# Scan chain of an attention and expert kernel in three instructions per step, with ScalarE and VectorE work reordered

### Which function is being tuned?

```python
# attention: q, k, v, a_re, a_im are 4 x 8 x 768 x 48
mag = np.sqrt(a_re * a_re + a_im * a_im)
scale = np.minimum(mag, 0.999) / (mag + 1e-06)
a_re_n, a_im_n = (a_re * scale, a_im * scale)
for t in range(S):
    new_re = ar * S_re - ai * S_im
    new_im = ar * S_im + ai * S_re
    S_re, S_im = (new_re + kv, new_im)
    y[:, :, t] = np.einsum('bhd,bhde->bhe', q[:, :, t], S_re)
# dense: x is 3072 x 384, w1 to w3 are 384 x 768
h = np.maximum(np.maximum(x @ w1, x @ w2), x @ w3)
x = h @ w_out
# experts: 8, with 384 x 1024 and 1024 x 384 weights
expert_idx = np.argmax(logits, axis=1)
out[mask] = gate_w[mask, None] * (np.maximum(x[mask] @ w1[e], 0.0) @ w2[e])
```

### Which lines change?

From group 5 on (TURNED), a step of GpSimd's chain has one addition over both parts in the place of a difference and a sum of half the size. For it ScalarE writes, a quarter of the group at a time, a copy of the decays with real and imaginary parts exchanged and the imaginary one negated (`turn`); GpSimd waits for each quarter, and ScalarE for GpSimd's use of the half of `turn` that it writes over. The joins of group 4 move to chunks 6 and 7, and the first join of group 5 to chunk 7. In chunks whose end has joins, VectorE takes the last maximum ahead of them, and the inverse roots' two instructions move to the next chunk. ScalarE makes the high parts of h at the head of a chunk, ahead of the staging, and the keys' copy and rotation change places in the first chunks. In chunks 1, 3 and 5 the second maximum comes earlier. Three small tiles share the room of others. Left out below are those tiles and their semaphore.

```diff
@@ -20,6 +20,8 @@
 RING = 4
 BLK = 16
 NBLK = HALF // BLK
+QUARTER = BLK // 4
+TURNED = 5
...
-        c_re = sb1("c_re", [R, 8, 2, W])
-        c_im = sb1("c_im", [R, 8, 2, W])
+        c_re = sb1("c_re", [R, NBLK, 2, W])
+        c_im = sb1("c_im", [R, NBLK, 2, W])
+        turn = sb1("turn", [R, NBLK, 2 * QUARTER, 2, W])
         l_re = sb1("l_re", [P, BLK, 2, W])
         l_im = sb1("l_im", [P, BLK, 2, W])
...
+        def links_after(done):
+
+            return 2 * done - max(0, done - steps_before(TURNED))
+
...
         joins_early[4] = [(3, 0)]
         joins_late[4] = [(3, 1)]
         joins_early[5] = [(3, 2)]
-        for g in range(4, NG):
-            joins_early[2 * g - 2] = [(g, 0), (g, 1)] if g < 6 else [(g, 1)]
+        joins_early[6] = [(4, 0)]
+        joins_late[6] = [(4, 1)]
+        joins_head = {7: [(4, 2)]}
+        for g in range(5, NG):
+            joins_late[2 * g - 3] = [(g, 0)]
+            joins_early[2 * g - 2] = [(g, 1)]
             joins_late[2 * g - 2] = [(g, 2)]
-            if g >= 6:
-                joins_late[2 * g - 3] = [(g, 0)]
...
+
+            def turn_quarter(g, part):
+
+                if not TURNED <= g < NG:
+                    return
+                if part == 0:
+                    act.wait_ge(pads_loaded, 16 * min(RING, max(RING - DIRECT, g + 1 - DIRECT)))
+                    act.wait_ge(ring_loaded[g % RING], 32 * (g // RING + (1 if g % RING >= DIRECT else 0)))
+                old, at = g - (1 if part < 2 else 0), (part + 2) % 4
+                if old >= TURNED:
+                    act.wait_ge(chain_prod, 2 * (steps_before(old) + (at + 1) * QUARTER - 1))
+                first = max(1, part * QUARTER)
+                count, to = (part + 1) * QUARTER - first, first % (2 * QUARTER)
+                for x in range(2):
+                    nc.scalar.activation(turn[:, :, to:to + count, x, :], ring_b[:, g % RING, :, first:first + count, 1 - x, :], ACT.Copy,
+                                         scale=1.0 if x else -1.0).then_inc(turn_ready, 1)
...
-                for m in norms_in(n - 1) if maxima_first(n - 1) else ():
+                headed = n in joins_head
+                if prev2:
+                    moe_h_hi(n - 2, 1)
+                for m in norms_in(n - 1) if maxima_first(n - 1) and not headed else ():
                     norm_rest(m, norm_of(m))
...
-                if prev2:
-                    moe_h_hi(n - 2, 1)
+                if now and n in (2, 4):
+                    rotation(n)
+                if headed:
+                    moe_copy(n - 1, 0)
+                    for m in norms_in(n - 1):
+                        norm_rest(m, norm_of(m))
+                    kp_copy(n)
...
-                if prev:
+                if prev and not headed:
                     moe_copy(n - 1, 0)
-                if now and 1 <= n < 6:
+                if 1 <= n < 6:
+                    kp_copy(n)
+                if n in (1, 3, 5):
                     rotation(n)
-                for m in norms[:1]:
+                for m in norms[:1] if n != 1 else ():
                     norm_mag(m, norm_of(m))
-                if now:
...
+                if n == 1:
+                    norm_mag(6, norm_of(6))
+                if now and n >= 6 and not headed:
+                    kp_copy(n)
...
+                if now and n % 2 == 0:
+                    turn_quarter(n // 2 + 2, 1)
+                if now and n % 2 == 1:
+                    turn_quarter((n + 3) // 2, 3)
...
+                if now and n % 2 == 0:
+                    turn_quarter(n // 2 + 2, 2)
+                if now and n % 2 == 1:
+                    turn_quarter((n + 5) // 2, 0)
                 for m in norms if not maxima_first(n) else ():
                     norm_rest(m, norm_of(m))
...
-                    dve.wait_ge(chain_step, 2 * (steps_before(g) + steps_of(g)))
+                    dve.wait_ge(chain_step, links_after(steps_before(g) + steps_of(g)))
...
                 if n == 1:
-                    for g, number in early[:2]:
-                        join(g, number)
-                if prev2:
+                    join(*early[0])
+                if prev2 and not maxima_first(n - 1):
                     moe_max(n - 2, 1, 2)
                 if n == NC:
                     dve.wait_ge(low_step, 5)
                     nc.vector.tensor_copy(low[0:1, 0:1], sc[0:1, 0, 0:1]).then_inc(low_known, 1)
                 if prev:
                     moe_x_lo(n - 1)
+                if n == 1:
+                    join(*early[1])
+                for g, number in joins_head.get(n, ()):
+                    join(g, number)
+                if maxima_first(n - 1):
+                    for m in ending:
+                        norm_inverse(m, norm_of(m))
+                    moe_h_lo(n - 2, 1)
                 for m in ending:
                     norm_apply(m, norm_of(m))
                 for m in norms[:1]:
                     norm_m2(m, norm_of(m))
-                if prev2:
+                if prev2 and not maxima_first(n - 1):
                     moe_h_lo(n - 2, 1)
...
-                for m in norms[1:]:
-                    norm_m2(m, norm_of(m))
                 if more and n >= 2 and not late_z:
                     z_norm(n + 1)
                 for g, number in early[:1] if not late_z else ():
                     join(g, number)
                 if prev:
                     moe_max(n - 1, 0, 1)
+                if late_z:
+                    moe_max(n - 1, 0, 2)
+                for m in norms[1:]:
+                    norm_m2(m, norm_of(m))
                 if more and (n < 2 or late_z):
                     z_norm(n + 1)
-                if n == 0:
-                    norm_apply(5, norm_of(5))
                 if now:
...
-                if prev:
+                if prev and not late_z:
                     moe_max(n - 1, 0, 2)
-                for g, number in early[1:] if not late_z else ():
-                    join(g, number)
                 for m in norms[1:]:
                     norm_sum(m, norm_of(m))
                 if more:
                     q_decay(n + 1)
                     k_decay(n + 1)
+                if n == 0:
+                    norm_apply(5, norm_of(5))
                 if maxima_first(n):
                     moe_max(n - 1, 1, 1)
                     moe_h_lo(n - 1, 0)
+                    moe_max(n - 1, 1, 2)
                 for g, number in late:
                     join(g, number)
-                for m in norms:
+                for m in norms if not maxima_first(n) else ():
                     norm_inverse(m, norm_of(m))
                 if prev and not maxima_first(n):
                     moe_max(n - 1, 1, 1)
...
-                    wait(pool, chain_step, 2 * done)
+                    wait(pool, chain_step, links_after(done))
                     nc.gpsimd.tensor_tensor(c_re[:, 0:count, :, :], cur, bc(prev[:, :, 0, :], 2, 2), ALU.mult).then_inc(chain_prod, 1)
+                    if g >= TURNED:
+                        if j == 1 or j % QUARTER == 0:
+                            pool.wait_ge(turn_ready, 2 * (4 * (g - TURNED) + j // QUARTER + 1))
+                        nc.gpsimd.tensor_tensor(c_im[:, :, :, :], turn[:, :, j % (2 * QUARTER), :, :], bc(prev[:, :, 1, :], 2, 2), ALU.mult).then_inc(chain_prod, 1)
+                        pool.wait_ge(chain_prod, 2 * (done + 1))
+                        nc.gpsimd.tensor_tensor(cur, c_re[:, :, :, :], c_im[:, :, :, :], ALU.add).then_inc(chain_step, 1)
+                        continue
                     nc.gpsimd.tensor_tensor(c_im[:, 0:count, :, :], cur, bc(prev[:, :, 1, :], 2, 2), ALU.mult).then_inc(chain_prod, 1)
                     pool.wait_ge(chain_prod, 2 * (done + 1))
                     nc.gpsimd.tensor_tensor(cur[:, :, 0, :], c_re[:, 0:count, 0, :], c_im[:, 0:count, 1, :], ALU.subtract).then_inc(chain_step, 1)
...
-                chain_steps(g, range(1, 13))
+                most = 13 if g < TURNED else 12
+                chain_steps(g, range(1, most))
                 turns(g - 1)
-                chain_steps(g, range(13, BLK))
+                chain_steps(g, range(most, BLK))
```

More of the change, by code:

```diff
@@ L86, in attention_moe_program @@
         low = sb("low", [1, 1], I32)
-        sel_v = sb("sel_v", [P, D])
-        sel_y = sb("sel_y", [D, P])
         sel_all = sb("sel_all", [D, 3 * P])
-        emb_sb = sb("emb_sb", [E, HD])
         emb_s = sb("emb_s", [E, 8])
@@ L151, in attention_moe_program @@
         emb_sq = x2_sb[0:E, :]
+        emb_sb = st_x[0:E, :, :, :].rearrange("e x h d -> e (x h d)")
+        spare = n_sq[:, :, :, :].rearrange("p i x w -> p (i x w)")
+        sel_v, sel_y = spare[:, 0:D], spare[0:D, P:2 * P]
         phase1.close()
@@ L246, in attention_moe_program @@
         chain_step = sem("chain_step")
+        turn_ready = sem("turn_ready")
         span_prod = sem("span_prod")
@@ L896, in _ @@
                 if n == 0:
+                    kp_copy(0)
```

(10 more changed lines are left out.)

### What does the profiler show before the change?

How to read it: one execution, slowest core, us unless ns; L and a number is a source line. 1 busy time by engine, 2 the same in 40 slices (tenths; PEclk the granted TensorE clock), 3 DMA queues, 4 the chain that set the end, 5 groups by cost and what they waited for, 6 DMA issues and landing times.

```text
span 904.9 us, 18765 instructions
## 1 busy us (share of the span) xinstructions
PE 798.0 (88%) x6641; PEld 740.6 (82%) x6642; DVE 641.8 (71%) x1046; ACT 483.0 (53%) x977; POOL 508.3 (56%) x873
## 2 busy tenths in 40 slices
PE   0567898988988999999999999949999999999995
PEld 0435887878878888888899999938999999997894
DVE  5989789899797989899887755277332353547821
ACT  5685857776766767776545654234211242436611
POOL 1199989799999999999985000003323333234322
PEclk9769899999999999999999999977999999999998
DMA  9401152453424242423311110445511142417211
GB/s 305 130 11 43 32 146 76 117 132 96 116 76 110 77 111 93 112 76 84 86 51 56 56 41 22 159 150 184 192 35 49 50 153 79 154 59 269 97 36 45
DMA packets 41876, 89.74 MB, mean 99 GB/s; under 512 B 6264, under 2 KB 23680, under 8 KB 40480
## 3 DMA queue, kind: packets, MB, share of 16 engines
q1 hardware_dynamic: 37632, 76.04, 27.7%
q0 software_dynamic: 4160, 12.60, 4.2%
HBM read 69.74 MB, written 17.69 MB: 97 GB/s over the span
## 4 chain that ended last, share of the span: by engine, by line
PE 51%; POOL 17%; DVE 17%; issue 7%; ACT 4%; DMA 2%; ACTq 0%; DVEq 0%; SPq 0%; POOLq 0%
POOL c_im L2102 5%; POOL c_re L2101 4%; PE yu L1731 4%; PE yu L1735 4%; PE yu L1732 4%; POOL ring L2105 4%; PE mm L1731 4%; POOL ring L2104 4%; PE mm L1735 3%; PE mm L1732 3%; PE tr L2003 2%; PE mm L2004 2%; PE tr L2004 2%; PE mm L2003 2%; PE mm L2005 2%
## 5 line engine op out<-in xcount | busy, mean ns | idle before, releaser
L1731 PE MATMUL mm<-up_hi,x_hi 128*128 128x384 f32 x432 | 156.4, 362 | 3.0 <-DVE h_sb L1194 2.6
L1732 PE MATMUL mm<-up_lo,x_hi 128*128 128x384 f32 x432 | 147.5, 341 | 0.0
L2101 POOL TENSOR_TENSOR c_re<-ring 112x128 f32<-112x128 f32 x165 | 106.0, 642 | 58.0 <-DVE ring L1147 36.4
L2178 POOL DMA_INDIRECT out_rows<-g_o,rows_out x30 | 35.3, 1176 | 145.4 <-DVE g_o L1583 132.4
L2102 POOL TENSOR_TENSOR c_im<-ring 112x128 f32<-112x128 f32 x165 | 114.4, 693 | 0.0
L1735 PE MATMUL mm<-up_hi,x_lo 128*128 128x384 f32 x432 | 99.8, 339 | 1.2 <-DVE x_lo L1182 1.2
L2105 POOL TENSOR_TENSOR ring<-c_re,c_im 112x64 f32<-112x64 f32 x165 | 97.0, 588 | 0.0
L2104 POOL TENSOR_TENSOR ring<-c_re,c_im 112x64 f32<-112x64 f32 x165 | 88.0, 533 | 12.9
L2154 POOL DMA_INDIRECT g_in<-x_scratch,rows_in x34 | 37.9, 1114 | 94.1 <-DVE rows_in L1546 69.0
L1731 PEld LDWEIGHTS mm<-up_hi,x_hi 128*128 128x128 f32 x432 | 82.5, 191 | 8.2 <-issue 4.3
L1194 DVE TENSOR_TENSOR h_sb<-mm,h_sb 128x384 f32<-128x384 f32 x96 | 52.8, 550 | 44.0 <-PE mm L1735 43.8
(11 more groups left out here) (261 smaller groups left out, 2242.7 us busy)
## 6 DMA issues: line engine op xcount, KB each, us to landing
raw<-in_moe_w SPq DMA_DIRECT2D x16, 1536.0 KB, 9.1
a_dn<-in_a_laid SPq DMA_DIRECT2D x18, 384.0 KB, 7.1
an_scratch<-a_dn SPq DMA_DIRECT2D x18, 384.0 KB, 2.3
ring<-an_scratch SPq DMA_DIRECT2D x18, 384.0 KB, 5.6
q_in<-in_q_laid SPq DMA_DIRECT2D x24, 224.0 KB, 2.8
k_in<-in_k_laid SPq DMA_DIRECT2D x24, 224.0 KB, 3.1
v_in<-in_v_laid SPq DMA_DIRECT2D x24, 192.0 KB, 3.2
x_scratch<-x_sb SPq DMA_DIRECT2D x24, 192.0 KB, 2.0
```

The lines of the kernel that those rows point to most:

```text
L1731: nc.tensor.matmul(out, hi[:, x, :], w_hi(x), start=(x == 0), stop=False)
L1732: nc.tensor.matmul(out, hi[:, x, :], w_lo(x), start=False, stop=False)
L2101: nc.gpsimd.tensor_tensor(c_re[:, 0:count, :, :], cur, bc(prev[:, :, 0, :], 2, 2), ALU.mult).then_inc(chain_prod, 1)
```

### What were the times without the change?

| | |
|---|---|
| device time, median of 3 | 907.92 us (907.36 to 908.9) |
| profiled execution, its own time | 906.64 us |
| its span | 904.9 us |
| TensorE matmul busy | 798.0 us, 88% |
| VectorE busy | 641.8 us, 71% |
| GpSimd busy | 508.3 us, 56% |
| ScalarE busy | 483.0 us, 53% |
| GpSimd's share of the chain that ended last | 17% |

### What happened to the run time?

The edit hardly moved the run time (-0.42%).

The changed kernel takes 905.2 us (median of 5 runs, 902.69 to 906.66), the kernel before 908.69 us (5 runs, 907.36 to 908.9) beside it. The ratio is 0.9958, with a 95% interval of 0.9942 to 0.9974: about 3.8 us faster by the ratio (3.5 us by the medians), where 12 to 13 us were forecast.

A forecast was written before the change was run, and what follows sets the result against it. Between 200 and 450 us no engine alone was taken as the limit; TensorE's idle time there, about 20 us, capped the gain. A bit more than half, 12 to 13 us, gave 895.5 us, range 885 to 907 us.

The forecast's parts named there:

- The price of a step, 2.46 to about 2.0 us, 7 us per group: GpSimd's chain, groups 5 to 11: the new addition, priced between the two products, cuts a step to about 2.0 us.
- Groups 5 and 6 stand on the path, up to 14 us: Only these groups' GpSimd steps bound the chain of waits: at most 14 of 49 us show, VectorE taking part back.
- The waits of 11.8 and 6.7 us go, and half of that is gain: TensorE's waits for the last maximum (11.8 us) and h's high part (6.7 us) mostly go, part becoming later scores.
- Nothing for the first 200 us: Start of the kernel, before about 200 us: no gain was counted there.
- The way to the other side, a join that waits for the fourth quarter and copies that delay the staging: First join waits 2 us per chunk pair for GpSimd, copies delay ScalarE's staging: about 913 us; slower had chance 0.13.

### Why was the prediction right in its direction and wrong in its size?

The main cause of the measured outcome: the new order of VectorE's and ScalarE's work alone, with four GpSimd instructions in every step, brings all of the gain, a ratio of 0.9958 (0.9938 to 0.9977), which is also that of the whole change, and the three-instruction steps bring nothing on top; put alone into the kernel before they made it slower, 1.0039 (1.0026 to 1.0053). The forecast was 12 to 13 us from both, between about 200 and 450 us, and nothing ahead of them; 3.8 us came in all. The lead was 2.2 us at chunk 6 (209 us) and 2.5 us at chunk 17 (447 us), and TensorE's idle time between 200 and 450 us, of which more than half was to be won, went from 20.5 to 20.4 us.

**The price of a step, 2.46 to about 2.0 us, 7 us per group.** Mis-sized. From 209 us on a step took 2.13 us for 2.45 us before, 0.32 us less and 4.8 us per group. The new addition took 699 ns, a little above the range taken for it (642 to 693 ns), and the two products beside it grew from 662 and 661 to 721 and 712 ns.

**Groups 5 and 6 stand on the path, up to 14 us.** This step failed. The chain of waits did leave GpSimd earlier, at 244 us for 291 us before; in the kernel with the new order and the old steps it left only at 371 us. All the same that kernel took 904.26 us and the changed one 905.2 us, at the same ratio. Behind GpSimd stood a ring of about the same length: VectorE's maxima, decays, join and inverse roots, ScalarE's rest, staging and keys' copy, TensorE's states. Before, this ring took 21.06 us per chunk while GpSimd, busy for 46.9 of 50 us, kept the same pace, so to take one of the two away brought almost nothing. What lead there was at chunk 8, 1.3 us on the kernel with the new order alone (255.13 and 256.42), was gone by chunk 9 for another reason: TensorE's clock was granted at 0.92 in chunk 8 and at 1.00 in the other kernel, and TensorE was busy for 1.6 us longer.

**A side effect that was not in the sum: in the old order the shorter steps make the ring longer.** From chunk 10 to 17, at a clock of 1.00, the period was 21.06 us before and 21.59 us with the steps alone. In the new order it was 20.84 us with the old steps and 21.13 us with the new ones, but 0.23 us of that difference is one chunk in which the clock was granted at 0.92; without it 0.06 us are left. ScalarE's work on the copies is not the reason: made from a constant tile and added alone to the kernel before, the copies left the period at 21.06 us and the time at a ratio of 0.9984 (0.9969 to 0.9998), and the changed kernel without them kept 21.16 us. With the steps alone `k_t` (the keys times their decay) took 1.37 us for 1.27 us and other VectorE instructions with two inputs in SBUF were longer too, while its maxima, with one input in PSUM, stayed at 0.55 us. But `x_lo` and `q_in`, also with two inputs in SBUF, became shorter, `k_t` took 1.37 us with four-instruction steps as well when the staging was moved forward, and VectorE's busy time grew by only 0.8 us while the seven chunks took 3.7 us longer. So these runs show that the new steps made the old order's ring longer; by which way stays open, between VectorE's longer instructions and GpSimd's waits for the copies, through which the chain of waits ran in chunks 11 and 13.

The Trainium skill, page "SBUF — State Buffer", section "Who interferes with whom", says that a VectorE instruction with two SBUF inputs contends with a GpSimd instruction that reads SBUF, that the ports they share are an exclusive lock, and that a VectorE instruction with at most one SBUF input, outside the 2-port modes, stays clear of GpSimd. The traces agree in who is touched: with the new steps put alone into the kernel before, `k_t` rose from 1.27 to 1.37 us and `k_in`, also with two inputs in SBUF, from 0.54 to 0.68 us, and the maxima stayed at 0.55 us. That VectorE waits out a whole GpSimd instruction isn't seen in them: the two lengths of `k_t` lie 0.14 us apart, and the shortest new addition took 0.45 us.

**The waits of 11.8 and 6.7 us go, and half of that is gain.** The waits went, but summing them was wrong. TensorE isn't the limit there, so its waits only say where in the ring it stands idle: its wait for the keys' copy grew from 4.0 to 20.8 us in their place. What counts is the ring. The order took 1.28 us out of its part from the staging to the next states (6.87 to 5.59), and put 0.53 us (the last maximum, ahead of the join) and 0.45 us (`x_lo`, ahead of the inverse roots) into two others, as the kernel with the new order and the old steps shows: 0.22 us per chunk net (21.06 to 20.84), or 1.6 us over seven chunks.

**Nothing for the first 200 us.** Wrong in the other direction. Chunk 5 began 7.3 us earlier (184.58 for 191.85), chunk 6 2.2 us, chunk 10 3.0 us. With the new order alone chunks 5 and 10 began 7.5 and 3.4 us earlier, so it is the order that did it; which of its moves is open, as they were not tried one by one. A part of the 7.3 us may be the clock: in chunks 3 and 4 it was granted at 0.93 before the change, and at 1.00 and 0.92 after it. Some 5 us were lost by chunk 6; the load of decays with which GpSimd's path begins landed only 2.9 us earlier (165.5 us for 168.4). That this lead is the one seen at chunk 10 is argued only, for at chunk 8 the two kernels stood level (255.13 and 255.09).

**The way to the other side, a join that waits for the fourth quarter and copies that delay the staging.** It was real in its first half and small: with the steps put alone into the kernel before, the chain of waits ran from the fourth quarter's copy through GpSimd's last four steps to the join in two of seven chunks. VectorE waited 0.8 us for GpSimd in two joins between 290 and 450 us; of the 44.8 us that GpSimd waited for the copies no more than these 0.8 us is seen on VectorE as a wait. The copies delayed no staging: the part from the staging to the next states took 6.86 us with them and 6.87 us before.

A check of the ring itself: with the roots' rest moved behind the staging, the same work took 900.32 us, ratio 0.9891 (0.9859 to 0.9923), with a period of 20.51 us. In that order VectorE waited 4.6 us for GpSimd's four-instruction steps, and the shorter steps are then worth 3.0 us by the medians (903.34 to 900.32; the ratios' intervals meet at 0.9923).

### What carries over to other kernels?

Where several engines are busy for over 90% of a stretch, don't add up the waits of one; follow the ring from one iteration's mark to the next, and ask of each moved instruction whether it enters or leaves that ring. Fewer instructions on one engine don't make the loop shorter when a second limit has the same pace. Look at the granted clock of each iteration before a difference of some tenths of a us per iteration is explained: here one chunk's clock made up most of such a difference. And when a change has two parts, time each alone, for here one was all of the gain and the other a loss.

### What did the runs show of the hardware?

One VectorE instruction, `k_t` (112 x 1024, two inputs in SBUF), took one of two durations between 299 and 447 us, 1.22 to 1.23 or 1.36 to 1.38 us, and always the shorter once GpSimd's chain had ended. The long form came in two of seven chunks before the change and in all seven after it, while GpSimd's busy time between 350 and 400 us fell from 46.93 to 39.27 us. With the staging moved forward and the old steps it came in all seven chunks too, with GpSimd busy for 47 us of 50. How much VectorE is held up doesn't follow from GpSimd's busy share.

TensorE's granted clock fell to its lower level after some waits of about 1.8 us and not after others: in the changed kernel it was 0.52 for the first 1.8 us of chunk 13, after a wait of 1.84 us, and 1.00 in chunks 10 and 12, after waits of 1.81 us. The states of chunk 13 then took 1.80 us for 1.07 us.
